# A three-stage kernel: fillers ahead of attention, a reordered routing, one empty pass in the experts' loop, and one product moved to GpSimd

### Which function is being tuned?

```python
for t in range(S):                                   # attention: 4 x 8 heads, 768 steps, 48 wide
    state = f[:, :, t, :, None] * state + np.einsum('bhd,bhe->bhde', k[:, :, t], v[:, :, t])
    y[:, :, t] = np.einsum('bhd,bhde->bhe', q[:, :, t], state)
...
xn = x / (np.linalg.norm(x, axis=-1, keepdims=True) + 1e-06)   # x: 3072 x 384
logits = xn @ en.T / tau                             # 8 experts
expert_idx = np.argmax(logits, axis=1)
...
for e in range(E):
    mask = expert_idx == e
    h = np.maximum(x[mask] @ w1[e], 0.0)             # 384 -> 1024
    out[mask] = gate_w[mask, None] * (h @ w2[e])
...
return (x @ w_a) * (x @ w_b) @ w_out                 # 384 -> 1536 -> 384
```

### Which lines change?

Fillers run on TensorE from the first memset on (seven) and after each of the first three transposes of decay sums (eight each); eight fillers instead of three follow the token list's transpose. In routing, ScalarE takes its part of the one-hot rows (eight instead of seven) and the first weight split ahead of the square root. GpSimd makes one gather with a list of zeros ahead of the real ones; the loads of the later token lists wait for the first group's last gather. The first `up` block takes its two products with the high part first, and a group starts when its high parts are there. The experts' loop on TensorE has one pass more: pass 0 holds the first transposes and skips the group, and the surplus groups stand inside the last pass. The second token block's product goes from VectorE to GpSimd, with a semaphore of its own, on which the readers wait instead. Counts of semaphores follow.

```diff
     EARLY = TILES - B + 1
-    BY_DVE = 17
+    BY_DVE = 16
     assert 2 + C <= FULL
...
         sp_eng.wait_ge(zero_written, 32)
+        sp_eng.wait_ge(xin_loaded[TB - 1], 32)
         for j in range(1, NT):
-            if j == 2:
-                sp_eng.wait_ge(xin_loaded[TB - 1], 16)
             begin = sp_eng.value_load(tile_begin[0:1, j:j + 1], min_val=0, max_val=TOKENS)
             sp_eng.dma_start(source[:, (j - 1) * TB:j * TB], token_table[bass.ds(begin, T), :].rearrange("(t p) o -> p (t o)", p=P),
                              allow_slow_non_contiguous=True).then_inc(next_loaded if j == 1 else later_loaded, 16)
...
 
+        pool.memset(ones[:, :], 1.0).then_inc(const_ready, 1)
         for i in range(2):
             pool.memset(sp[i][:, :, :, D:], 0.0).then_inc(const_ready, 1)
         pool.memset(ident[:, :], 0.0).then_inc(const_ready, 1)
         pool.memset(tri[:, :], 1.0).then_inc(const_ready, 1)
-        pool.wait_ge(const_ready, 4)
+        pool.wait_ge(const_ready, 5)
...
         pool.memset(carry[:, :, 1:], 1.0)
         pool.memset(carry[:, :, 0:1], 0.0).then_inc(const_ready, 1)
         pool.affine_select(out=tri[:, :], in_=tri[:, :], compare_op=ALU.is_ge, fill=0.0, base=0,
                            pattern=[[1, P]], channel_multiplier=-1).then_inc(const_ready, 1)
-        pool.memset(ones[:, :], 1.0).then_inc(const_ready, 1)
...
+        pool.wait_ge(const_ready, SETUP)
+        pool.indirect_dma_start(out=xin[:, TB - 1, :], out_offset=None, in_=xd,
+                                in_offset=bass.IndirectOffsetOnAxis(ap=place_row[:, 0:1], axis=0)).then_inc(xin_loaded[TB - 1], 16)
         pool.wait_ge(token_ready, 1)
 
         def gather_x(j):
...
-                    if t == TB - 1:
-                        pool.wait_ge(xin_loaded[t], j * 16)
+                if t == TB - 1:
+                    pool.wait_ge(xin_loaded[t], j * 16 + 16)
                 pool.indirect_dma_start(out=xin[:, t, :], out_offset=None, in_=xd,
                                         in_offset=bass.IndirectOffsetOnAxis(ap=index, axis=0)).then_inc(xin_loaded[t], 16)
 
...
+        def h_second(n):
+            pool.wait_ge(combined, n * MADE + MADE_C12)
+            to = held[home[n // FB2 * 2 + 1, n % FB2]]
+            pool.tensor_tensor(to[:, :], part2[:, :], part3[:, :], ALU.mult).then_inc(second_made, 1)
+
         pool.wait_ge(placed_loaded, 16)
         for n in range(QUADS):
+            if n:
+                h_second(n - 1)
             for s in taken[n]:
                 if s % FB2 == FB2 - 1:
                     store_block(s // FB2)
-        for s in tail:
-            if s % FB2 == FB2 - 1:
-                store_block(s // FB2)
+        h_second(QUADS - 1)
+        store_block(C - 1)
 
 
     @block.scalar
...
 
-        act.wait_ge(ssq_ready, TILES)
-        act.activation(r["norm"][:, :], ssq_all[:, :], ACT.Sqrt).then_inc(norm_ready, 1)
         act.wait_ge(low_known, 1)
         for i in range(BY_DVE, TILES):
             act.activation(off[:, i - BY_DVE, :], column[:, :], ACT.Square, bias=r["low"][:, i:i + 1], scale=-1.0).then_inc(rest_ready, 1)
         act.wait_ge(rest_ready, TILES - BY_DVE)
         act.activation(in_low[:, BY_DVE:, :], off[:, :, :], ACT.Relu, bias=1.0, scale=-1.0).then_inc(rest_ready, 1)
-        for i in range(PAIRS):
+        w1_high(0, 0)
+        act.wait_ge(ssq_ready, TILES)
+        act.activation(r["norm"][:, :], ssq_all[:, :], ACT.Sqrt).then_inc(norm_ready, 1)
+        for i in range(1, PAIRS):
             w1_high(0, i)
 
         def x1_high(j, t):
...
-        def keep(n, after, to, of, holder):
+        def keep(n, after, to, of):
             act.wait_ge(product_done, n * PRODUCTS + after)
-            if n:
-                act.wait_ge(combined, (n - 1) * MADE + holder)
+            if n and to is part1:
+                act.wait_ge(combined, (n - 1) * MADE + MADE_H0)
+            elif n:
+                act.wait_ge(second_made, n)
             elif to is part3:
                 act.wait_ge(x2l, low_count(0, 5 + T4))
             act.activation(to[:, :], of[:, :], ACT.Copy).then_inc(kept, 1)
...
     def _(pe):
+        def keep_warm(n, to=5):
+            for _ in range(n):
+                pe.matmul(bank[to][:, 0:P], ones[:, :], ones[:, :], start=True, stop=True)
+
+        pe.wait_ge(const_ready, FOR_WARMTH)
+        keep_warm(7, 7)
         pe.wait_ge(const_ready, FOR_PE)
 
         def exponents(m, b, early=False):
...
                     exponents(m - 1, (b - 1) % B, early=first and b < 2)
+                    if first:
+                        keep_warm(8, 7)
                 if not (first and b < 2):
                     keys(m - 2, (b - 2) % B, early=first and b < 3)
...
         pe.transpose(bank[6][0:TILES, 0:P], r["token"][:, :], ident[:, :]).then_inc(tokenT_done, 1)
-        keep_warm(3)
+        keep_warm(8)
 
         def transpose_tile(j, t):
-            pe.wait_ge(xin_loaded[t], j * 16 + 16)
...
                 cols = slice(P * f, P * f + P)
+                if f == 0:
+                    for w in (w1_hi, w1_lo):
+                        for k in range(KM):
+                            pe.matmul(bank[0][:, 0:n], w[:, k, cols], x1_hi[:, k, 0:n], start=(k == 0 and w is w1_hi), stop=False)
+                    pe.wait_ge(x1l, j * TB + -(-n // P))
+                    for k in range(KM):
+                        last_op = pe.matmul(bank[0][:, 0:n], w1_hi[:, k, cols], x1_lo[:, k, 0:n], start=False, stop=(k == KM - 1))
+                    last_op.then_inc(up_done, 1)
+                    continue
                 for k in range(KM):
                     for w, x in ((w1_hi, x1_hi), (w1_hi, x1_lo), (w1_lo, x1_hi)):
                         last_op = pe.matmul(bank[f % 4][:, 0:n], w[:, k, cols], x[:, k, 0:n],
...
         def group(j, n, i):
-            pe.wait_ge(x1l, j * TB + -(-n // P))
+            pe.wait_ge(x1l, j * TB + 1)
+            pe.wait_ge(x1h, j * TB + -(-n // P))
             up(j, n)
             if i is not None:
-                wide = pe.value_load(tile_wide[0:1, bass.ds(i + 1, 1)], min_val=0, max_val=1)
+                wide = pe.value_load(tile_wide[0:1, bass.ds(i, 1)], min_val=0, max_val=1)
             pe.wait_ge(y_copied, j * KM + 1)
             down(j, 0, n, True)
             if i is not None:
-                with pe.If(i < FULL - 1):
+                with pe.If(i < FULL):
                     for t in range(TB - 1):
                         transpose_tile(j + 1, t)
                     transpose_fourth(j + 1, wide)
             for m in range(1, KM):
                 down(j, m, n, False)
 
-        transpose_tile(0, 0)
-        keep_warm(1)
-        transpose_tile(0, 1)
-        keep_warm(2)
-        pe.wait_ge(groups_ready, 1)
-        more = pe.value_load(tiles_used[0:1, 2:3], min_val=0, max_val=NT - FULL)
-        first_wide = pe.value_load(tile_wide[0:1, 0:1], min_val=0, max_val=1)
-        transpose_tile(0, 2)
-        transpose_fourth(0, first_wide)
-        keep_warm(3)
-        with pe.Fori(0, FULL) as j:
-            chosen = pe.value_load(tile_wide[0:1, bass.ds(j, 1)], min_val=0, max_val=1)
-            with pe.If(chosen < 1):
-                group(j, 3 * P, j)
-            with pe.If(chosen > 0):
-                group(j, TW, j)
-        with pe.If(more > 0):
-            with pe.Fori(0, NT - FULL) as extra:
-                with pe.If(extra < more):
-                    for t in range(TB):
-                        transpose_tile(extra + FULL, t)
-                    group(extra + FULL, TW, None)
-
+        with pe.Fori(0, FULL + 1) as i:
+            with pe.If(i > 0):
+                j = i * (FULL - 1) // FULL
+                chosen = pe.value_load(tile_wide[0:1, bass.ds(j, 1)], min_val=0, max_val=1)
+                with pe.If(chosen < 1):
+                    group(j, 3 * P, i)
+                with pe.If(chosen > 0):
+                    group(j, TW, i)
+                with pe.If(i > FULL - 1):
+                    more = pe.value_load(tiles_used[0:1, 2:3], min_val=0, max_val=NT - FULL)
+                    with pe.If(more > 0):
+                        with pe.Fori(0, NT - FULL) as extra:
+                            with pe.If(extra < more):
+                                for t in range(TB):
+                                    transpose_tile(extra + FULL, t)
+                                group(extra + FULL, TW, None)
+            with pe.If(i < 1):
+                transpose_tile(0, 0)
+                keep_warm(1)
+                transpose_tile(0, 1)
+                keep_warm(2)
+                transpose_tile(0, 2)
+                pe.wait_ge(groups_ready, 1)
+                wide = pe.value_load(tile_wide[0:1, 0:1], min_val=0, max_val=1)
+                transpose_fourth(0, wide)
+                keep_warm(3)
 
         def product(n, p, to, w, x, begin=False, first_signal=None):
             x_hi, x_lo = ((direct_hi[p % 2][:, x, :], y_cols(p, x, yT_lo)) if x < 5 else
...
```

(31 more changed lines are left out.)

### What did one profiled run look like?

How to read it: one execution, slowest core, us unless ns; L and a number is a source line. 1 busy time by engine, 2 the same in 40 slices (tenths; PEclk the granted TensorE clock), 3 DMA queues, 4 the chain that set the end, 5 groups by cost and what they waited for, 6 DMA issues and landing times.

```text
span 800.6 us, 14741 instructions
## 1 busy us (share of the span) xinstructions
PE 781.9 (98%) x5244; PEld 709.3 (89%) x5245; DVE 527.2 (66%) x922; ACT 379.3 (47%) x720; POOL 143.4 (18%) x209
## 2 busy tenths in 40 slices
PE   5999999899999999999999999999999999999998
PEld 4899987699999999998888888888888888888898
DVE  6788887757454543647878888666766765676542
ACT  4777774546444454535444445332443443344232
POOL 5544441413324123100000001000200100010021
PEclk9999999799999999999999999999999999999999
DMA  9777761664533442531111111101210210120011
GB/s 217 183 206 199 199 210 53 158 200 168 187 119 117 157 143 93 198 116 31 53 39 41 41 40 61 57 21 40 79 33 27 66 55 20 40 80 20 0 40 40
DMA packets 60094, 77.02 MB, mean 96 GB/s; under 512 B 12785, under 2 KB 49678, under 8 KB 58894
## 3 DMA queue, kind: packets, MB, share of 16 engines
q1 hardware_dynamic: 55694, 65.37, 27.3%
q0 software_dynamic: 4352, 11.04, 4.4%
HBM read 66.92 MB, written 9.48 MB: 95 GB/s over the span
## 4 chain that ended last, share of the span: by engine, by line
PE 95%; ACT 2%; issue 1%; DVE 1%; DMA 1%; POOL 0%; ACTq 0%; DVEq 0%
PE sums L1184 9%; PE high_banks L1184 9%; PE sums L1125 9%; PE low_banks L1114 7%; PE scores L1114 7%; PE scores L1178 6%; PE scores L1177 6%; PE scores L1174 6%; PE low_banks L1174 5%; PE low_banks L1178 5%; PE low_banks L1177 5%; PE high_banks L1125 4%; PE scores L952 4%; PE sums L968 3%; PE high_banks L941 3%; PE sums L959 2%
## 5 line engine op out<-in xcount | busy, mean ns | idle before, releaser
L658 POOL DMA_INDIRECT out<-out_sb,placed x24 | 25.0, 1042 | 444.2 <-ACT out_sb L872 438.3
L861 ACT ACTIVATE part<-scores 128x512 f32<-128x512 f32 x72 | 43.0, 598 | 129.1 <-DVE part L1661 86.0
L1548 DVE TENSOR_TENSOR wab_lo<-wab_raw,wab_hi 128x640 fp32r<-128x640 f32 x72 | 59.0, 820 | 11.9 <-ACT wab_hi L793 11.9
L867 ACT ACTIVATE h_hi<-held 128x512 fp32r<-128x512 f32 x72 | 43.3, 626 | 48.1 <-DVE held L1657 36.3
L1670 DVE TENSOR_TENSOR h_lo<-held,h_hi 128x512 fp32r<-128x512 f32 x72 | 49.1, 685 | 18.6 <-ACT h_hi L867 18.6
L1532 DVE SCALAR_TENSOR_TENSOR h_lo<-low_banks,h_hi 128x432 fp32r<-128x432 f32 x32 | 19.3, 605 | 54.8 <-ACT h_hi L780 54.6
L793 ACT ACTIVATE wab_hi<-wab_raw 128x640 fp32r<-128x640 f32 x72 | 52.6, 732 | 1.9 <-DVE wab_raw L1543 1.9
L1174 PE MATMUL low_banks<-direct_hi,wab_hi 128*128 128x512 f32 x132 | 51.4, 390 | 0.4 <-DVE mixed_lo L1573 0.4
L1178 PE MATMUL low_banks<-direct_hi,wab_lo 128*128 128x512 f32 x132 | 51.7, 391 | 0.0
L1177 PE MATMUL low_banks<-yT_lo,wab_hi 128*128 128x512 f32 x132 | 51.6, 391 | 0.0
L861 ACT ACTIVATE part<-low_banks 128x512 f32<-128x512 f32 x36 | 21.5, 597 | 60.0 <-DVE part L1661 38.3
(11 more groups left out here) (264 smaller groups left out, 2187.7 us busy)
## 6 DMA issues: line engine op xcount, KB each, us to landing
wab_raw<-in_wab SPq DMA_DIRECT2D x36, 384.0 KB, 3.6
w_raw<-in_w SPq DMA_DIRECT2D x8, 1536.0 KB, 6.5
w_raw<-in_w SPq DMA_DIRECT2D x32, 384.0 KB, 4.5
tok<-in_tok SPq DMA_DIRECT2D x48, 192.0 KB, 3.2
qk_all<-in_chan SPq DMA_DIRECT2D x48, 192.0 KB, 3.3
xd<-xst SPq DMA_DIRECT2D x24, 192.0 KB, 1.9
wout_raw<-in_wout SPq DMA_DIRECT2D x1, 1536.0 KB, 6.5
wout_raw<-in_wout SPq DMA_DIRECT2D x1, 768.0 KB, 4.4
```

What stands on the lines that cost most here:

```text
L861: act.activation(to[:, :], of[:, :], ACT.Copy).then_inc(kept, 1)
L867: act.activation(h2_hi[h2_at(s)][:, :], held[home[order[s]]][:, :], ACT.Copy).then_inc(h2h, 1)
L1548: dve.tensor_tensor(wab_lo[n % 2][:, blocks, :], wab_raw[n % 2][:, 6 * part:6 * part + 5, :], wab_hi[n % 2][:, blocks, :].bitcast(fp32), A ...
```

### What were the times without the change?

| what | value |
|---|---|
| median of three runs | 802.32 us (802.14 to 802.35) |
| the profiled execution's own time | 801.86 us |
| span of its records | 800.6 us |
| TensorE (PE) busy | 781.9 us, 98% |
| VectorE (DVE) busy | 527.2 us, 66% |
| ScalarE (ACT) busy | 379.3 us, 47% |
| GpSimd (POOL) busy | 143.4 us, 18% |
| mean granted TensorE clock | 0.99 |

### What was expected?

The prediction took TensorE, busy 98% of the span, to bound the kernel. It summed 802.3 - 2.8 (start) - 2.9 (routing) = 796.6 us and, with something lost on the way, forecast 797.0 us, range 794.8 to 800.0.

### Did it help?

Change in run time: +1.1%.

The changed kernel takes 811.29 us (median of four runs, 810.66 to 811.64) against 802.34 us before, taken on the same chip: a ratio of 1.0111, 95% interval 1.0095 to 1.0127. The profiled execution has a span of 810.0 us.

What follows compares the result with a forecast made beforehand.

Steps and rivals of the forecast that it cites:

- the groups follow one another without a gap: Experts' loop: with no gap between groups, the empty pass and the moved surplus groups bring nothing.
- The start: First transposes of decay sums: fillers from the first memset raise the clock before 4.65 us, saving 2.8 us.
- The rival: Start: fillers don't raise the clock, 10.3 us of them meet 3.9 us of idle; about 808 us; slower had chance 0.07.
- The routing: Routing before the first group: its first product at about 150.3 us instead of 153.16 us, a gain of 2.9 us.
- the token list: Routing: ScalarE's square root and table load go behind the rows that find tokens, bringing the list forward 1.0 us.
- the gather: Routing: still takes 3.3 us to land, and perhaps leaves sooner after an earlier gather.
- The fillers: Routing: eight fillers during the gather should bring the transposes back to full speed; no separate size given.
- The product on GpSimd: Second token block: about 1.28 us on GpSimd instead of VectorE's 0.69 us, several us to spare, so no effect.

### Why was the prediction wrong?

**The main cause: TensorE waited for its own code after the first group.** The prediction said that the groups follow one another without a gap, and so put the empty pass and the moved surplus groups at nothing. In the changed kernel TensorE stood idle for 7.3 us after the first group, and the granted clock, 1.00 (2.4 GHz) from 150 us up to then, was 0.50 (1.2 GHz) from 180.7 to 190.9 us; the first two groups took 10.5 us more than before. The data were ready at 179.07 us, the first product came at 185.71 us, and three packets of TensorE's code of 16 KB arrived around it, some 3.2 us apart. The branch past the unused group body took 5.11 us (0.34 us before) and the one past the surplus groups 3.14 us; with the code at hand such a branch takes 0.2 to 0.35 us.

Two parts of the change bring this about, and each is enough:

- *Where the loop's code stands.* The 36 added fillers moved it by 144 instructions (the group's code in the changed kernel by some 85, since there the first transposes stand behind it). Before, a code packet arrived at 172.99 us, 3.8 us ahead of the branch; in the changed kernel the last one had come 12.9 us ahead of it. With the loop put back to its old form and everything else changed, the kernel still took 808.8 us. The same kernel with 28 fillers that never run, which complete the shift to a whole packet, took 800.4 us. And the kernel before, with nothing but 36 fillers that never run, took 807.7 us instead of 802.7 us.
- *The surplus groups inside the loop.* Every pass now jumps past a third body too. With the group's code moved back to its old place in a packet, the changed kernel took 808.3 us: the first branch then cost 0.34 us, and the one past the surplus groups 5.6 us. With only these groups put back behind the loop, at the unlucky place, it took 808.5 us. Without the empty pass, but with the surplus groups in the loop, the idle time was 7.9 us, as with it: the empty pass doesn't cause this wait, and doesn't spare it.

The step that failed is a reading of the old trace: no gap between groups was taken for a property of the loop, and the change to it was put at nothing. It was a property of the place of the loop's code: with other code ahead of it and a third body inside it, the first two groups lost 10.5 us. The sum counted the fillers' time and not their instructions.

The Trainium skill has the rule, in "Runtime: NRT & Kernel Launch", section "Instruction fetch mechanics": code is streamed in blocks of 16 KiB (256 instructions), and a taken branch to a block that isn't loaded stalls until it has been fetched. The trace agrees, with packets of 16 KB, 256 instructions apart in straight code, and branches of 5.11 and 3.14 us. The Trainium skill also gives about 108 ns for a compare-and-branch, in "Advanced Engine Details and Errata", section "Control Flow Timing". Here it differed: 0.07 to 0.09 us not taken, 0.2 us taken, and up to 6.5 us where the code was missing.

**The start: right.** Fillers from the first memset on were to bring the clock up before the first transposes and save 2.8 us. The clock was up at about 7 us instead of 21.6 us, and attention ended 2.5 us earlier. The rival, fillers that don't raise the clock and a time of 808 us, had the right side and nearly the right size by chance: it isn't what happened.

**The routing: 2.9 us were counted, none came.** The prediction put the first group's first product at about 150.3 us instead of 153.16 us and subtracted this beside the start's 2.8 us. If 150.3 us is the time in the changed kernel, the earlier end of attention alone gives it, and the start is counted twice; if not, the sum puts this product at 147.5 us. It came at 151.0 us; from the rank products on, routing took 17.8 us instead of 17.5 us. Of the terms, the token list came 0.7 us sooner instead of 1.0, the gather left 0.7 us sooner after it, and from the landing to the first product it took 0.6 us less. The term that ate these was the gather, priced at its old 3.3 us: it took 5.6 us to land. The first group's weight loads were on the DMA engines at the same time, which were fully busy from 141 to 144 us (356 to 415 GB/s), while before those loads had ended when the gather's data moved. That the loads held it up is read from these rows; no run tested it. In the changed kernels without an empty pass the gather took 4.4 to 5.9 us, so most of the delay doesn't come from that pass. A part may: fifteen of the gather's sixteen parts had landed at 145.71 us, and the last came 1.06 us later, while a packet of code was on its way from 144.38 us. In the two other kernels with an empty pass the last part came 0.8 and 1.5 us behind the others, in those without one at most 0.16 us. The empty pass's own branch, past the group, took 5.46 us and ended with that last part, so an earlier landing alone would not have started the transposes earlier.

The fillers were to bring the transposes to full speed. They ended 2.1 us before the data came, and the clock rose only at 149.95 us, during the last transposes. In one variant it did work: without the empty pass, but with the surplus groups in the loop, the clock was back at 1.00 from 143.55 us, three transposes took 0.55 us instead of 0.90, and routing took 16.1 us.

**The product on GpSimd: priced right, its slack wrong.** It was said to cost 1.28 us in place of VectorE's 0.69 us with several us to spare. It took 1.31 us in the mean, but the first took 1.72 us, and TensorE waited 1.1 us behind it. With the product back on VectorE that wait was gone, and the feed-forward stage took 0.9 us less.

What is left of the change without the wait for code is what the changed kernel with the loop in its old form and 28 fillers that never run measured: 800.4 us, 0.2% faster than before, not the 797 us of the prediction; the 3.4 us between them are mostly the routing's 2.9.

Not tried: the changed kernel at other places, to find one at which both branches find their code, and an earlier gather with the weight loads held back.

### What carries over to other kernels?

Instructions cost more than their time: whatever is added ahead of a loop moves its code against the packets in which it is fetched, and the first far branch may wait 5 us with every engine idle and the clock falling behind it. So before a small loss or gain is put down to an edit, look for a wait that no engine released, with code packets in it, and run a control: the same number of instructions in a branch that is never taken. Keep rarely run bodies out of a loop, since its first pass pays for jumping past them; and when a chain is brought forward, ask which transfers it will now run into.

### What did the runs show of the hardware that was not expected?

- 36 products that never ran cost the kernel before 5 us, and 28 more gave the changed one with the old loop 8.4 us back.
- Only the passes up to the first group's pay. The empty pass's own branch took 5.3 to 6.5 us in the three kernels that have one, and in the first group's pass one or two branches took 3.0 to 6.4 us. After that the loop of three bodies fetched no code from 185.5 to 385 us, nor did that of two bodies before, between 180.5 and 369.91 us.
- The granted clock in the profile's rows stands at 1.00 from the first microsecond, in both kernels, though the first products ran at half speed: the same 16 products for the scores took 2.08 us early in the kernel before and 1.16 us later. At the start of a profile the clock is read from durations.
